# Hash-masked attention, gated convolution and Fourier mixing on one core: zero products on all 128 rows, GpSimd's tables later, heads 2 and 3 loaded sooner and rounded by VectorE, finer waits in the Fourier part

## The chip, the cores and the metric

The kernel is one program on one core of a Trainium2 chip. The metric is its device time in microseconds (us); the time of a kernel is the median of several runs. One execution was recorded by the hardware profiler, and all rows below are from it. TensorE (PE) multiplies matrices; VectorE (DVE), ScalarE (ACT) and GpSimd (POOL) work element by element; SyncE (SP) starts nearly all the transfers (DMAs). Each engine takes its instructions strictly in the order of the program and stands still at a wait on a semaphore until that is met; whatever stands behind it waits too.

## The reference, cut to what matters

Three parts follow each other, in float32, for 2 batches of 768 rows and 512 channels (8 heads of 64):

```python
# attention, per head: a key is seen by a query only if their 6-bit hashes agree
q_bits, k_bits = q @ proj > 0, k @ proj > 0
scores = where(q_bucket == k_bucket, (q @ k.T) / 8, -1e9)
x = softmax(scores) @ v                      # (2, 768, 512) after the heads are joined
# gate
gate = sigmoid(causal_conv5(x, conv_w))
x = (gate * (x @ w_val)) @ w_out
# Fourier mixing and a feed-forward part
u = x + real(fft(fft(x, axis=1), axis=2))
un = (u - mean(u)) / sqrt(var(u) + 1e-6)
out = u + maximum(un @ w_ch1, 0) @ w_ch2
```

## The kernel before, in words

**High and low parts.** TensorE multiplies a rounded 32-bit form. To keep precision most operands are split: `hi` is the rounded value, `lo` is the rounded remainder, and a product is made of three (hi*hi, lo*hi, hi*lo). The roundings are made by ACT as a rule, the remainders by DVE or POOL. `product` (line 1323 of the profile) issues nearly every matmul of the kernel, so that line says little by itself; the operands' names tell the stage.

**Attention, 0 to about 262 us.** There are 16 heads with 6 units each; a unit `i` is the score tile of 128 queries against all 768 keys of a head. The loop over `i` starts at -5, and every engine runs the same loop with its own share of it, so that the order of the code is the order on the engine. At `i`, PE makes the scores of unit `i+4` (`scores`; two products for each half of the keys, from the stacked tiles `a1q`, `a1k`, `a2q`, `a2k`); DVE takes the row maximum of unit `i+4` (`neg_max`); ACT makes the exponentials of unit `i+3` (`exps`, tile `probs`). For each two units PE turns `probs` (`turn_probs`, line 1399), ACT and DVE split the turned tiles (`turned_hi`, `turned_lo`; `pa`, `pb`, `pc`), and PE multiplies them with the values `v` (`weigh_v`, lines 1417 to 1424).

A pair of heads is hashed together by twelve products (`hash_pair`); DVE turns the signs into 0 and 1 (`sign_bits`), ACT scales them (`scale_kbits`), and SP carries them into the stacked tiles (`stack_bits`). The stacked tiles of heads 0 and 1 are made in a prologue of their own. Heads 2 and 3, the first pair of the loop's own pattern, go this way: SP loads `qk_raw` (`load_qk`), POOL scales it (`scale_qk`, line 601), ACT rounds it (`hi_qk`, line 734, at `i` = 0 and 1), POOL makes the remainder (`lo_qk`, line 606, at `i` = 1 and 2), and PE hashes at `i` = `HASH_1` = 3. The score tiles of the loop share two pairs of PSUM banks in turn (`RING`): a unit's scores can't start before the exponentials of the second use before it have been taken.

**Gate, about 262 to 324 us.** `values` makes x @ w_val for half a batch at a time; DVE multiplies it with the gate (`gate_value`, tile `gv`), ACT rounds it (`g_hi`), DVE makes the remainder (`lo_gv`, line 1092, tile `g_lo`), and `output` multiplies it with w_out; the second `output` of batch 0 needs all eight `g_lo`. In the same stretch POOL does the last head's `scale_x` (line 627, tile `xT`), three memsets, and the remainders of four tables for the Fourier part (`lo_table`, line 666, `wb_lo`). DVE goes on with the remainders `x_lo` of batch 1, the last convolution and the first folds of rows.

**Fourier part, about 324 to 380 us.** For each batch, `along_sequence` (four pieces, `spectra`) is followed on ACT and DVE by the split spectrum (`hi_seq`, `lo_seq`, tiles `pq_t_hi`, `pq_t_lo`), and by `along_channels` for six row tiles `t`. Each of these ends with a small zero product: `u0t` (channel 0, set apart by `fold_zero` on DVE, tiles `y_raw`, `y_parts`) times the constant row `zero_row`. DVE adds the result to the rows (`add_mixed`, `y<-y,psum`) and gathers statistics. Tile `t` waits until `add_mixed` has emptied its banks. Between the tiles of batch 1 PE turns the normed rows (`turn_un`; `un` is made by `normed`, line 1230); its third turn reuses a bank that `lo_un` (line 1238, `unt_lo`) must have read.

**Feed-forward, about 380 to 655 us.** Dense products on PE; the first needs all three `unt_lo`.

Of the kernel before, what the change touches and what calls it, by code (L numbers as in the profile page):

```python
# [13 lines left out]
P = 128  # L14
# [3 lines left out]
NH = B * H  # L18
# [11 lines left out]
RAWS = 4  # L30
# [10 lines left out]
HASH_1 = 3  # L41
# [83 lines left out]
def build(nc, qk, v, proj, conv_w, w_a, w_b, w_1, w_2, ident_in, pen_in, out):  # L125
    ctx = ExitStack()
    with ctx:
# [284 lines left out]
        def _(sp):  # L412
# [67 lines left out]
            stack(1)  # L480
            load_v(0)
            stack_bits(1)
            load_qk(2)
            load_qk(3)
# [58 lines left out]
        def _(pool):  # L543
# [74 lines left out]
            def scale_x(n):  # L618

                par, slot = n % 2, n // 2  # L620
                rows = slice(par * D, (par + 1) * D)
                pool.wait_ge(rec_loaded[par], 16 * (slot + 1))
                pool.wait_ge(sums_ready, HT * (n + 1))
                if par:
                    pool.wait_ge(wa_split, min(NH, n + 2))
                by_query = lambda ap: ap.rearrange("r (p t) -> r p t", t=T)
                pool.tensor_tensor(by_query(xT[rows, slot * S:(slot + 1) * S]), sums[rows, :].rearrange("r (t p) -> r p t", t=T),  # L627
                                   by_query(rec_b[rows, :]), ALU.mult).then_inc(x_ready, 1)
# [86 lines left out]
        def _(act):  # L715
# [3 lines left out]
            def hi_qk(n):  # L719

                if n < 2:
                    act.wait_ge(qk_loaded[n], 16)
                    act.wait_ge(pen_loaded, 16)
                    act.activation(qk_hi[n][:, :], qk_raw[n][:, :], ACT.Copy, scale=pencol[:, 1:2]).then_inc(qk_hi_ready, 1)
                    return
                if n >= RAWS:
                    act.wait_ge(qk_loaded[n % RAWS], 16 * (n // RAWS + 1))
                    act.activation(qk_raw[n % RAWS][0:D, :], qk_raw[n % RAWS][0:D, :], ACT.Copy, scale=SCALE).then_inc(qk_scaled, 1)  # L728
                act.wait_ge(qk_scaled, n - 1)
                act.wait_ge(hashed, n // 2)  # L730
                if n == 2:
                    act.wait_ge(first_rows, 2)
                act.wait_ge(set_loaded[(n - 2) % SETS], set_count(n - 2))
                act.copy(qk_hi[n % 2][:, :], qk_raw[n % RAWS][:, :]).then_inc(qk_hi_ready, 1)
# [80 lines left out]
            for i in range(FIRST, UNITS + 4):  # L815
# [14 lines left out]
                if i % (2 * T) == 8 and 1 < pair + 2 < NPAIR or i == 0:  # L830
                    hi_qk(2 if i == 0 else 2 * (pair + 2))
                if i % (2 * T) == 10 and 1 < pair + 2 < NPAIR or i == 1:
                    hi_qk(3 if i == 1 else 2 * (pair + 2) + 1)
# [159 lines left out]
        def _(dve):  # L993
# [12 lines left out]

            def first_bits():
# [101 lines left out]
            for i in range(FIRST, UNITS + 4):  # L1109
# [12 lines left out]
                if i % 2 == 1 and 0 <= i < UNITS:  # L1122
                    turned_lo(i // 2, 1)
                if hash_at(i) is not None:
                    sign_bits(hash_at(i))
# [141 lines left out]
            fold_tile(1, 5)  # L1267
            fold_zero(1)
            for t in range(2, T):
                add_mixed(0, t)  # L1270
# [48 lines left out]
        def _(pe):  # L1319
# [198 lines left out]
            def along_channels(b, t):  # L1518

                if b == 0 and t >= 2:  # L1520
                    pe.wait_ge(u_step, 2 * (t - 1))
                if b > 0:
                    pe.wait_ge(u_step, 2 * (T * b + t - 2))
                bank = channel_banks(b, t)
                for m in range(CM):
                    if t == 0:
                        pe.wait_ge(seq_lo_ready, 2 * (len(SEQ) * b + 3 + m))
# [5 lines left out]
                if t == 0:  # L1533
                    pe.wait_ge(u0_lo_ready, 2 * (b + 1))
                pe.matmul(psum[:, bank, 0:NC_], u0t[0:D, t * P:(t + 1) * P], zero_row[0:D, :], start=False, stop=True).then_inc(ch_done, 1)  # L1535
# [39 lines left out]
            for t in range(T):  # L1575
# [126 lines left out]
```

## Time and profile before

| | us |
|---|---|
| median of 3 runs | 655.6 (655.25 to 656.67) |
| the profiled execution | 657.0 |
| its span, first to last instruction | 655.2 |
| PE busy in it | 628.0 |

The profiled execution's own time is 1.8 us more than its span. In timeline rows the first number is the start in us from the span's start, the second the duration in us, then engine and line, the operation, what is written and what is read, and the count; a bracket holds the idle time of the engine just before and what ended it. "SPq" rows are the issue of a transfer, not the transfer itself.

### The profile page before, as it was taken

Reading aid. Unit: us, or ns where it says so; the run is one execution under the profiler, and the core shown is the slowest. Engines: PE = TensorE matmul, PEld = TensorE weight load, DVE = VectorE, ACT = ScalarE, POOL = GpSimd, SP = SyncE. Lnnn points to the kernel's source line nnn. Section 1 sums busy time; section 2 is a strip of 40 time slices with the busy share of each in tenths; the row PEclk is TensorE's granted clock in tenths of the full one; section 3 lists DMA queues with packets and bytes.
Section 4 is the critical chain, followed back from the end, with each engine's and each line's share of the span. In section 5 each row is a group of like instructions: output and inputs, shape, how many; then the busy total and the mean of one; then the engine's idle time right before and its main releaser. Section 6 shows DMA issues by size and latency. Waiting matters only on the chain.

```text
span 655.2 us, 10226 instructions
## 1 busy us (share of the span) xinstructions
PE 628.0 (96%) x3684; PEld 577.6 (88%) x3684; DVE 370.9 (57%) x607; ACT 321.6 (49%) x629; POOL 214.6 (33%) x231
## 2 busy tenths in 40 slices
PE   5699999999999999989999999999999999999997
PEld 4589998989898989979988899899999998999996
DVE  6467889889898888795656886212321232221112
ACT  5588889797978798645344643321211121111110
POOL 0724263657565678163136574320000000000000
PEclk9899999999999999989999999999999999999999
DMA  8835565656665533100050530001000100010001
GB/s 206 225 99 158 125 166 117 165 123 164 146 164 126 137 80 107 35 0 1 2 189 5 192 130 1 1 0 49 1 0 0 48 0 0 0 49 1 0 1 48
DMA packets 36841, 50.16 MB, mean 77 GB/s; under 512 B 18304, under 2 KB 20608, under 8 KB 36800
## 3 DMA queue, kind: packets, MB, share of 16 engines
q1 hardware_dynamic: 36720, 49.43, 27.6%
q8 instruction: 24, 0.39, 0.2%
q10 hardware_dynamic: 80, 0.20, 0.1%
q14 instruction: 17, 0.14, 0.1%
HBM read 24.99 MB, written 3.19 MB: 43 GB/s over the span
## 4 chain that ended last, share of the span: by engine, by line
PE 80%; ACT 8%; issue 4%; DVE 3%; DMA 2%; POOL 1%; SPq 1%; ACTq 0%; DVEq 0%; POOLq 0%
PE psum L1323 63%; PE psum L1399 6%; PE psum L1424 4%; ACT probs L760 3%; PE psum L1417 2%; PE psum L1418 2%; DVE g_lo L1092 1%; ACT qk_raw L728 1%; ACT pb_hi L769 1%; PE psum L1547 1%; DMA qk_raw<-in_qk 1%; POOL qk_lo L606 1%; DMA a2k<-hash_bits 0%; PE psum L1535 0%; ACT pc L769 0%
## 5 line engine op out<-in xcount | busy, mean ns | idle before, releaser
L1292 DVE SCALAR_TENSOR_TENSOR h_lo<-psum,h_hi 128x384 fp32r<-128x384 f32 x64 | 35.7, 558 | 170.4 <-ACT h_hi L975 170.4
L975 ACT ACTIVATE h_hi<-psum 128x384 fp32r<-128x384 f32 x64 | 31.5, 491 | 177.2 <-PE psum L1323 177.2
L1030 DVE TENSOR_REDUCE neg_max<-psum 128x1 f32<-128x770 f32 x96 | 91.1, 952 | 8.5 <-PE psum L1323 7.2
L760 ACT ACTIVATE probs<-psum,neg_max 128x768 f32<-128x768 f32 x96 | 86.7, 904 | 4.5 <-DVE neg_max L1030 3.3
L1323 PE MATMUL psum<-a1k,a1q 128*128 128x384 f32 x192 | 77.0, 401 | 11.3 <-ACT probs L760 11.2
L1323 PE MATMUL psum<-unt_hi,w_hi 128*128 (+1 forms) x256 | 87.0, 340 | 0.0
L1323 PE MATMUL psum<-unt_lo,w_hi 128*128 (+1 forms) x256 | 86.2, 337 | 0.0
L1323 PE MATMUL psum<-unt_hi,w_lo 128*128 (+1 forms) x256 | 86.0, 336 | 0.0
L1323 PE MATMUL psum<-w_lo,h_hi 128*128 128x512 f32 x192 | 75.9, 395 | 0.0
L1323 PE MATMUL psum<-w_hi,h_lo 128*128 128x512 f32 x192 | 75.8, 395 | 0.0
L1323 PE MATMUL psum<-w_hi,h_hi 128*128 128x512 f32 x192 | 74.7, 389 | 0.0
L1399 PE MATMUL psum<-ident,probs 128*128 128x128 f32 x576 | 72.0, 275 | 0.9 <-ACT probs L760 0.9
L627 POOL TENSOR_TENSOR xT<-sums,rec_b 64x768 f32<-64x768 f32 x16 | 35.8, 2236 | 104.3 <-DMA rec_b<-rec_dram 77.5
L1399 PEld LDWEIGHTS psum<-ident,probs 128*128 128x128 f32 x576 | 67.1, 142 | 3.3 <-ACT probs L760 1.2
L1323 PE MATMUL psum<-a2k,a2q 96*128 96x384 f32 x192 | 65.8, 343 | 0.0
L1323 PEld LDWEIGHTS psum<-a1k,a1q 128*128 128x128 f32 x192 | 37.1, 193 | 19.2 <-ACT probs L760 14.0
L1323 PEld LDWEIGHTS psum<-unt_hi,w_hi 128*128 128x128 f32 x256 | 48.2, 188 | 2.4
L1323 PEld LDWEIGHTS psum<-unt_hi,w_lo 128*128 128x128 f32 x256 | 48.1, 188 | 2.2
L1424 PE MATMUL psum<-pc,v 128*128 128x256 f32 x192 | 49.3, 379 | 0.0
L1323 PEld LDWEIGHTS psum<-unt_lo,w_hi 128*128 128x128 f32 x256 | 48.0, 188 | 0.0
L1323 PEld LDWEIGHTS psum<-w_lo,h_hi 128*128 128x128 f32 x192 | 36.0, 188 | 7.6
L1323 PEld LDWEIGHTS psum<-w_hi,h_lo 128*128 128x128 f32 x192 | 36.0, 188 | 6.1
(150 smaller groups left out, 1371.8 us busy)
## 6 DMA issues: line engine op xcount, KB each, us to landing
w_raw<-in_w SPq DMA_DIRECT2D x8, 1024.0 KB, 7.7
qk_raw<-in_qk SPq DMA_DIRECT2D x16, 384.0 KB, 5.3
a1k<-qk_hi SPq DMA_DIRECT2D x31, 192.0 KB, 3.3
a2q<-qk_hi SPq DMA_DIRECT2D x16, 192.0 KB, 3.5
a2k<-qk_lo SPq DMA_DIRECT2D x16, 192.0 KB, 3.8
v<-in_v SPq DMA_DIRECT2D x16, 192.0 KB, 4.3
rec_b<-rec_dram SPq DMA_DIRECT2D x16, 192.0 KB, 3.7
out<-y SPq DMA_DIRECT2D x12, 256.0 KB, 2.1
```

The lines of the kernel that those rows point to most:

```text
L606: pool.tensor_tensor(qk_lo[n % RAWS][:, :], qk_raw[n % RAWS][:, :], bits(qk_hi[n % 2][:, :]), ALU.subtract).then_inc(qk_lo_ready, 1)
L627: pool.tensor_tensor(by_query(xT[rows, slot * S:(slot + 1) * S]), sums[rows, :].rearrange("r (t p) -> r p t", t=T), by_query(rec_b[rows, : ...
L728: act.activation(qk_raw[n % RAWS][0:D, :], qk_raw[n % RAWS][0:D, :], ACT.Copy, scale=SCALE).then_inc(qk_scaled, 1)
L760: act.activation(halves(probs[u % PBUF][:, :]), ring("s", u), ACT.Exp, bias=neg_max[:, col:col + 1], accum_out=den[:, col:col + 1]).then_i ...
L975: act.activation(h_hi[:, (j % 2) * HALF:(j % 2 + 1) * HALF], psum[:, j % 2, 0:HALF], ACT.Relu).then_inc(h_hi_ready, 1)
L1030: dve.tensor_reduce(neg_max[:, col:col + 1], psum[:, bank:bank + 2, 0:HALF + 1], AX.XY, ALU.max, negate=True).then_inc(max_done, 1)
L1292: dve.scalar_tensor_tensor(h_lo[:, half], psum[:, j % 2, 0:HALF], 0.0, bits(h_hi[:, half]), ALU.max, ALU.subtract).then_inc(h_lo_ready, 1)
L1323: mm = pe.matmul(dst, lhs, rhs, start=first and n == 0, stop=last and n == len(pairs) - 1)
L1399: mm = pe.transpose(psum[:, T_BANK + b, at_:at_ + P], probs[(2 * g + m % 2) % PBUF][:, kt * P:(kt + 1) * P], ident[:, :])
L1417: pe.matmul(dst, vs[par][:, w], hi[:, m * QW:(m + 1) * QW], start=b == 0 and m == 0, stop=False)
L1418: pe.matmul(dst, vs[par][:, w], lo[:, m * QW:(m + 1) * QW], start=False, stop=False)
L1424: mm = pe.matmul(dst, v1[par][:, w], buf[:, m * QW:(m + 1) * QW], start=False, stop=b == 2 and m == 1)
```

## The change

Five edits are made at once. SP issues the loads of heads 2 and 3 ahead of the first load of `v` and the hash bits of head 1. DVE, not ACT, rounds these two heads, at `i` = 1 and 2, and PE hashes them one unit later (`HASH_1` = 4). POOL's last `scale_x`, with the memsets and the four tables behind it, waits until all eight `g_lo` of batch 0 are made. The zero product takes all 128 rows of `u0t` and `zero_row` (the added rows of `u0t` hold zeros) in place of 64. And in the Fourier part `add_mixed(0, 2)` goes ahead of `fold_zero(1)`; the first two tiles of batch 1 wait for the half of the spectrum that they read, and their products are interleaved by the channel block `m`.

```diff
-HASH_1 = 3
+HASH_1 = 4
...
             stack(1)
+            load_qk(2)
+            load_qk(3)
             load_v(0)
             stack_bits(1)
-            load_qk(2)
-            load_qk(3)
             load_v(1)
...
                 rows = slice(par * D, (par + 1) * D)
+                if n == NH - 1:
+                    pool.wait_ge(g_lo_ready, 2 * CT)
                 pool.wait_ge(rec_loaded[par], 16 * (slot + 1))
...
-                if i % (2 * T) == 8 and 1 < pair + 2 < NPAIR or i == 0:
-                    hi_qk(2 if i == 0 else 2 * (pair + 2))
-                if i % (2 * T) == 10 and 1 < pair + 2 < NPAIR or i == 1:
-                    hi_qk(3 if i == 1 else 2 * (pair + 2) + 1)
+                if i % (2 * T) == 8 and 1 < pair + 2 < NPAIR:
+                    hi_qk(2 * (pair + 2))
+                if i % (2 * T) == 10 and 1 < pair + 2 < NPAIR:
+                    hi_qk(2 * (pair + 2) + 1)
...
+            def hi_qk(n):
+
+                dve.wait_ge(qk_scaled, n - 1)
+                dve.wait_ge(hashed, n // 2)
+                dve.wait_ge(first_rows, 2)
+                dve.wait_ge(set_loaded[n - 2], set_count(n - 2))
+                dve.tensor_copy(qk_hi[n % 2][:, :], qk_raw[n][:, :]).then_inc(qk_hi_ready, 1)
...
+                if i in (1, 2):
+                    hi_qk(i + 1)
                 if hash_at(i) is not None:
...
+            add_mixed(0, 2)
             fold_zero(1)
-            for t in range(2, T):
+            for t in range(3, T):
                 add_mixed(0, t)
...
-                for m in range(CM):
+                for m in parts:
                     if t == 0:
-                        pe.wait_ge(seq_lo_ready, 2 * (len(SEQ) * b + 3 + m))
+                        pe.wait_ge(seq_lo_ready, 2 * (len(SEQ) * b + 2 + m) + (1 if b > 0 else 2))
+                    if b > 0 and t == 2:
+                        pe.wait_ge(seq_lo_ready, 2 * len(SEQ) * (b + 1))
...
-                pe.matmul(psum[:, bank, 0:NC_], u0t[0:D, t * P:(t + 1) * P], zero_row[0:D, :], start=False, stop=True).then_inc(ch_done, 1)
+                if CM - 1 in parts:
+                    if t == 0:
+                        pe.wait_ge(u0_lo_ready, 2 * (b + 1))
+                    pe.matmul(psum[:, bank, 0:NC_], u0t[:, t * P:(t + 1) * P], zero_row[:, :], start=False, stop=True).then_inc(ch_done, 1)
...
-            for t in range(T):
+            for m in range(CM):
+                for t in range(2):
+                    along_channels(1, t, range(m, m + 1))
+            turn_un(0, 0)
+            for t in range(2, T):
                 along_channels(1, t)
```

On DVE at the start of the attention, from `i` = 1 on (the third row is `turned_lo(0, 1)`; `qk_hi_109` and `qk_hi_110` are the two buffers of rounded heads, `hash_bits` is `sign_bits(1)`), the rows before are

```order
L1030 TENSOR_REDUCE neg_max<-psum 128x1
L1036 SCALAR_TENSOR_TENSOR pb_lo_84<-psum,pb_hi_82 128x512
L1030 TENSOR_REDUCE neg_max<-psum 128x1
L1036 SCALAR_TENSOR_TENSOR pa_lo_81<-psum,pa_hi_79 128x512
L1030 TENSOR_REDUCE neg_max<-psum 128x1
L1036 SCALAR_TENSOR_TENSOR pb_lo_85<-psum,pb_hi_83 128x512
L1022 TENSOR_SCALAR hash_bits<-psum,pencol 128x768
```

and now

```order
L1037 TENSOR_REDUCE neg_max<-psum 128x1
L1043 SCALAR_TENSOR_TENSOR pb_lo_84<-psum,pb_hi_82 128x512
L1012 CAST qk_hi_109<-qk_raw_103 128x768
L1037 TENSOR_REDUCE neg_max<-psum 128x1
L1043 SCALAR_TENSOR_TENSOR pa_lo_81<-psum,pa_hi_79 128x512
L1012 CAST qk_hi_110<-qk_raw_104 128x768
L1037 TENSOR_REDUCE neg_max<-psum 128x1
L1043 SCALAR_TENSOR_TENSOR pb_lo_85<-psum,pb_hi_83 128x512
L1053 TENSOR_TENSOR sums<-psum,half_x_99 64x256
L1037 TENSOR_REDUCE neg_max<-psum 128x1
L1043 SCALAR_TENSOR_TENSOR pa_lo_80<-psum,pa_hi_78 128x512
L1029 TENSOR_SCALAR hash_bits<-psum,pencol 128x768
```

so that two roundings stand ahead of the maxima of units 6 and 7, and the signs stand three rows later.

On PE, the hash of heads 2 and 3 begins right behind the scores of unit 7 in the kernel before,

```order
L1323 MATMUL psum<-a1k_70,a1q_67 128x384
L1323 MATMUL psum<-a2k_76,a2q_73 128x384
L1323 MATMUL psum<-qk_hi_109,ph_hi 128x384
L1323 MATMUL psum<-qk_lo_107,ph_hi 128x384
L1323 MATMUL psum<-qk_hi_109,ph_lo 128x384
```

and now behind the third turn of `probs`:

```order
L1409 MATMUL psum<-ident,probs_115 128x128
L1409 MATMUL psum<-ident,probs_116 128x128
L1333 MATMUL psum<-qk_hi_109,ph_hi 128x384
L1333 MATMUL psum<-qk_lo_107,ph_hi 128x384
L1333 MATMUL psum<-qk_hi_109,ph_lo 128x384
```

Ten products with `v`, the scores of unit 8 and twelve turns moved from behind the hash to ahead of it.

On DVE in the Fourier part of batch 0, behind the last two folds, the kernel before has `fold_zero(1)` and then `add_mixed(0, 2)`:

```order
L1139 TENSOR_TENSOR fold<-y 128x512 x2
L1148 TENSOR_TENSOR y_raw<-y 128x3
L1149 TENSOR_TENSOR y_raw<-y 128x3
L1152 CAST y_parts<-y_raw 128x6
L1154 TENSOR_TENSOR y_parts<-y_raw,y_parts 128x6
L1175 TENSOR_TENSOR y<-y,psum 128x257
L1176 TENSOR_TENSOR y<-y,psum 128x255
```

and now

```order
L1148 TENSOR_TENSOR fold<-y 128x512 x2
L1184 TENSOR_TENSOR y<-y,psum 128x257
L1185 TENSOR_TENSOR y<-y,psum 128x255
L1187 BN_STATS stats<-y 128x6
L1188 BN_STATS stats<-y 128x6
L1157 TENSOR_TENSOR y_raw<-y 128x3
L1158 TENSOR_TENSOR y_raw<-y 128x3
L1161 CAST y_parts<-y_raw 128x6
L1163 TENSOR_TENSOR y_parts<-y_raw,y_parts 128x6
```

so that the four rows of `fold_zero` stand between the additions of tiles 2 and 3.

## Rows read from the trace of the kernel before

**Rows 1.** The page, part 1: busy us, share of the span, instructions.

```profile
PE 628.0 (96%) x3684; PEld 577.6 (88%) x3684; DVE 370.9 (57%) x607; ACT 321.6 (49%) x629; POOL 214.6 (33%) x231
```

**Rows 2.** The chain that ended last, 0 to 50 us: start, us, what.

```profile
14.34 3.91 DMA qk_raw<-in_qk
18.38 2.88 POOL qk_raw L601 x2
...
27.83 2.32 PE psum L1323 x12
...
31.10 0.88 PE psum L1424 x4
...
33.44 0.98 PE psum L1323 x4
34.42 1.31 PE psum L1399 x12
```

**Rows 3.** Timeline of the attention's start.

```profile
6.40 0.56 DVE L1082 CAST a1k<-qk_hi 64x768 fp32r<-64x768 f32 x1
...
11.95 0.93 SPq L425 DMA_DIRECT2D v<-in_v  x1
...
19.12 0.68 DVE L1036 SCALAR_TENSOR_TENSOR pb_lo<-psum,pb_hi 128x512 fp32r<-128x512 f32 x1
19.88 0.83 ACT L734 CAST qk_hi<-qk_raw 128x768 fp32r<-128x768 f32 x1 [2.14 <-POOL qk_raw L601]
...
21.75 0.66 PE L1323 MATMUL psum<-a1k,a1q 128*128 128x384 f32 x1 [3.54 <-ACT probs L760]
```

**Rows 4.** Timeline of the gate, 276 to 288 us, three engines.

```profile
276.41 2.26 POOL L627 TENSOR_TENSOR xT<-sums,rec_b 64x768 f32<-64x768 f32 x1 [13.86 <-issue]
280.07 8.80 POOL L666 TENSOR_TENSOR wb_lo<-wb_raw,wb_hi 128x836 fp32r<-128x836 f32 x4
...
279.69 0.55 DVE L1092 TENSOR_TENSOR g_lo<-gv,g_hi 128x384 fp32r<-128x384 f32 x1
283.13 3.90 DVE L1092 TENSOR_TENSOR g_lo<-gv,g_hi 128x384 fp32r<-128x384 f32 x2
...
282.04 0.33 PE L1323 MATMUL psum<-x_lo,wa_hi 128*128 128x384 f32 x1
287.09 0.50 PE L1323 MATMUL psum<-wa_hi,g_hi 128*128 128x512 f32 x1 [1.95 <-DVE g_lo L1092]
```

**Rows 5.** Windows: engines' busy us (instructions), PE's clock, DMA share, GB/s.

```profile
287.09:291.53 4.44, 4.44 (x13) 3.50 (x13) 4.44 (x4) 0.08 (x1) 1.78 (x1) 0.62 0.00 0
```

**Rows 6.** Timeline of PE around one zero product.

```profile
340.33 0.28 PE L1323 MATMUL psum<-wb_hi,pq_t_lo 128*128 128x256 f32 x1
340.45 0.28 PE L1323 MATMUL psum<-wb_lo,pq_t_hi 128*128 128x256 f32 x1
340.66 0.38 PE L1535 MATMUL psum<-zero_row,u0t 64*128 64x258 f32 x1
340.97 0.39 PE L1323 MATMUL psum<-wb_hi,pq_t_hi 128*128 128x258 f32 x1
341.19 0.28 PE L1323 MATMUL psum<-wb_hi,pq_t_lo 128*128 128x258 f32 x1
```

**Rows 7.** Timeline of the Fourier part, batch 0: DVE and PE.

```profile
350.97 1.14 DVE L1154 TENSOR_TENSOR y_parts<-y_raw,y_parts 128x6 fp32r<-128x6 f32 x1
...
352.83 0.39 PE L1323 MATMUL psum<-wb_hi,pq_t_hi 128*128 128x258 f32 x1 [0.54 <-DVE y L1176]
```

**Rows 8.** Timeline of the Fourier part, batch 1: DVE and PE.

```profile
367.94 4.03 DVE L1230 TENSOR_SCALAR un<-un,muvar,rstd 128x512 f32<-128x512 f32 x3
378.85 0.67 DVE L1238 TENSOR_TENSOR unt_lo<-psum,unt_hi 128x512 fp32r<-128x512 f32 x1
...
368.08 0.39 PE L1323 MATMUL psum<-wb_hi,pq_t_hi 128*128 128x258 f32 x1 [0.74 <-DVE pq_t_lo L1160]
380.12 0.44 PE L1323 MATMUL psum<-unt_hi,w_hi 128*128 x1
```

More of the change, by code:

```diff
@@ L725, in hi_qk @@
                     return
-                if n >= RAWS:
-                    act.wait_ge(qk_loaded[n % RAWS], 16 * (n // RAWS + 1))
-                    act.activation(qk_raw[n % RAWS][0:D, :], qk_raw[n % RAWS][0:D, :], ACT.Copy, scale=SCALE).then_inc(qk_scaled, 1)
+                act.wait_ge(qk_loaded[n % RAWS], 16 * (n // RAWS + 1))
+                act.activation(qk_raw[n % RAWS][0:D, :], qk_raw[n % RAWS][0:D, :], ACT.Copy, scale=SCALE).then_inc(qk_scaled, 1)
                 act.wait_ge(qk_scaled, n - 1)
                 act.wait_ge(hashed, n // 2)
-                if n == 2:
-                    act.wait_ge(first_rows, 2)
                 act.wait_ge(set_loaded[(n - 2) % SETS], set_count(n - 2))
@@ L1516, in spectra, with along_channels @@
                 along_sequence(b, 3)
[L1518 to L1523, printed above, removed]
+            def along_channels(b, t, parts=range(CM)):
+                if 0 in parts:
+                    if b == 0 and t >= 2:
+                        pe.wait_ge(u_step, 2 * (t - 1))
+                    if b > 0:
+                        pe.wait_ge(u_step, 2 * (T * b + t - 2))
                 bank = channel_banks(b, t)
-                for m in range(CM):
+                for m in parts:
                     if t == 0:
-                        pe.wait_ge(seq_lo_ready, 2 * (len(SEQ) * b + 3 + m))
+                        pe.wait_ge(seq_lo_ready, 2 * (len(SEQ) * b + 2 + m) + (1 if b > 0 else 2))
+                    if b > 0 and t == 2:
+                        pe.wait_ge(seq_lo_ready, 2 * len(SEQ) * (b + 1))
                     for a, base, cols in ((0, WB_COS, NC_), (1, WB_SIN, NS_)):
@@ L1532, in along_channels @@
                                 first=m == 0, last=a == 1 and m == CM - 1)
-                if t == 0:
-                    pe.wait_ge(u0_lo_ready, 2 * (b + 1))
-                pe.matmul(psum[:, bank, 0:NC_], u0t[0:D, t * P:(t + 1) * P], zero_row[0:D, :], start=False, stop=True).then_inc(ch_done, 1)
+                if CM - 1 in parts:
+                    if t == 0:
+                        pe.wait_ge(u0_lo_ready, 2 * (b + 1))
+                    pe.matmul(psum[:, bank, 0:NC_], u0t[:, t * P:(t + 1) * P], zero_row[:, :], start=False, stop=True).then_inc(ch_done, 1)
             def turn_un(r, t):
```

## The prediction

> **What bounds the kernel now.** I read the page first: PE is busy for 628.0 of 655.2 us [rows 1]. Only 27 us are idle, so a gain has to come from PE's waits, from stretches at half clock, or from PE steps that get shorter. I then read the chain of waits and the timelines at the three places that the edits touch, and look in each for what ends last.
>
> *The start.* The load of head 2 is issued at 14.34 and lands 3.91 later. POOL scales at 18.38, and from there the chain stays on POOL until PE's hash at 27.83, 2.32 long [rows 2]. Meanwhile ACT stands for 2.14 at its first rounding until POOL has scaled, then rounds for 0.83; the exponentials queue behind it, and PE's scores of unit 6 wait 3.54 for them, until 21.75 [rows 3]. Behind the hash (30.15) come the products with v until 31.98, a wait of 1.46 for the next exponentials, the scores of unit 8 (0.98) and the turns (1.31); unit 9 begins at 35.73 [rows 2].
>
> *The gate.* PE's last value product starts at 282.04, the second output at 287.09 after 1.95 of waiting for `g_lo`. One `g_lo` takes 0.55 between two POOL operations, but two of them take 3.90 beside the tables, which POOL runs without a gap from 280.07 to 288.87 [rows 4]. The wait has a second price: from 287.09 to 291.53 the granted clock averages 0.62 [rows 5], since it stands at its lower level, 1.2 GHz, for most of that stretch.
>
> *The Fourier part.* PE is nearly dense, but for 0.54 and 0.74 of waits for DVE [rows 7, 8] and a gap around each zero product [rows 6].
>
> **The change, part by part.** Loads sooner: SP issues them at 11.95, where `v` stood, so they may land sooner by 0 (the queue is full either way) to 2.39 [rows 2, 3]. POOL's chain behind them has no slack, so the hash's data would be ready at 27.83 to 25.44. `v` comes two issues later, which POOL's scaling, ahead of the split of `v`, hides.
>
> Rounding on DVE: the same number of columns in half the rows took DVE 0.56 [rows 3]. It stands behind `pb_lo`, which ends at 19.80; head 2's scaling, half of 2.88 after 18.38, ends at 19.82 even if nothing lands sooner, so DVE hardly waits there. Behind the two roundings stand the maxima of units 6 and 7, and behind those ACT's exponentials. Each costs from 0.56 to 0.56 plus one POOL operation, if it can't run beside one as `g_lo` couldn't; I take one such block, which the hash, still to come, hides.
>
> ACT loses 2.14 of standing and 0.83 of work, so unit 6 could start at 21.75 - 2.97 = 18.8. Head 1's bits are behind the loads now, two issues of at most 0.93 later; I take 19.3, with 18.8 and 20.7 as bounds. From there PE has, at the prices of rows 2, scores 0.98, turns 1.31, scores 0.98, products with `v` 1.83, scores 0.98, turns 1.31: the hash at 26.7. POOL is ready by then if the loads land 1.1 sooner, which I assume, since `v` and two transfers of bits are no longer ahead of them. The hash ends at 29.0 and unit 9 follows, at 35.73 before: **6.7** won. The bounds are 5.6 (hash at 27.83, its successors done before it) and 7.2 (unit 6 at 18.8). Late next are the bits of heads 2 and 3: DVE's signs, ACT's scaling and SP's two issues must be through before unit 12, three units after the hash; DVE and ACT stand idle for them, so I charge nothing, and each us that they are late would cost one.
>
> POOL later: `gv`, its rounding and the remainder follow PE's last value product. With 282.37 as its end, 0.55 each for `gv` and `g_lo` and as much for ACT's rounding, the last `g_lo` is there at about 284.1; PE needs it at 287.09 - 1.95 = 285.1. So the 1.95 go, and with them the half clock, (1 - 0.62) x 4.44 = 1.7: **3.6**. POOL now runs `xT` (2.26), the memsets (1.40, from 278.67 to 280.07) and the tables (8.80) from 284.1 to 296.6, in place of 288.87. What they block next is DVE's `x_lo`, convolution and first folds: 7.7 more of POOL's reading is three to four table operations, each of which lets one DVE operation through, so up to 4 are lost, from a start that is 2.9 earlier. DVE comes to the value stage of batch 1 about 1 later than before while PE comes 3.6 sooner; PE's first half of that stage needs nothing of DVE's and hides it. Bounds: 2 (the clock falls elsewhere) and 3.8.
>
> The rule that speaks against this edit is in the Trainium skill, SBUF — State Buffer, section "Who interferes with whom": a VectorE instruction with two inputs in SBUF shares a read interface with GpSimd instructions that read SBUF, and whichever starts first holds it while the other blocks. The two `g_lo` in 3.90 agree with it [rows 4]. By the rule at its strictest DVE gets in only when the tables are done; that is the second rival.
>
> Zero products: a normal product starts 0.12 after the one before it; around the zero product the steps are 0.21, 0.31 and 0.22 [rows 6]. On 128 rows it should cost 0.12, so 0.38 is won by each of twelve; the lower bound is 0. Beside this row stands the Trainium skill's TensorEngine Tiling (Array Packing), section "Key Properties": a change of tiling mode drains the engine. By that rule a 64-row product changes the mode and a 128-row one doesn't, and the gap goes whole.
>
> How much of it arrives is DVE's affair. In batch 0 two products ahead of the last output bring 0.76. `add_mixed(0, 2)` is no longer behind `fold_zero`, so tile 4's 0.54 wait goes. But `fold_zero` is now ahead of `add_mixed(0, 3)`, which tile 5 needs: DVE's work up to there is the same in another order, so tile 5 can come sooner only by the 0.76 that the folds come sooner, more or less one block such as `y_parts` suffered, six columns in 1.14 [rows 7]. That is 0 to 1.9; I take 0.7, and tile 5's own 0.38: **1.1**.
>
> In batch 1 the finer waits free at most the 0.74 and a little, and the zero products 6 x 0.38. But DVE works without a gap from the norming at 367.94 to the last `unt_lo` at 378.85 + 0.67 = 379.52, and PE starts the feed-forward at 380.12, for which it needs that `unt_lo` [rows 8]. None of DVE's rows there changes. So batch 1 can win 0.6 at most, and I take **0.55**. PE will stand instead ahead of its third turn of `un`.
>
> The sum: 6.7 + 3.6 + 1.1 + 0.55 = 12.0. Against the profiled execution's own 657.0 that is 645.0; the median lies 1.4 below that execution, so **643.6**.
>
> **The rivals.** *The loads land no sooner*: the queue moves as many bytes. POOL sets the hash at 27.83 and the start wins 5.6: 644.7. For it: 3.91 from issue to landing is a full queue.
>
> *The tables starve DVE*: DVE waits for POOL's end at 296.6 instead of slipping in; `x_lo`, convolution and folds come some 5 later than I reckon, and batch 1's outputs wait for `g_lo` as batch 0's did. The 3.6 are given back: 647.2. Against it: the two `g_lo` both got through within 3.90, with tables running on both sides.
>
> *DVE is not the bound in the Fourier part*: PE's own savings arrive whole, 12 x 0.38 + 0.54 + 0.74 = 5.8 in place of 1.65: 639.4. For it: POOL's blocks fall differently when the order shifts; against it: the dense rows of DVE.
>
> *DVE stands at its first rounding*: the one that ends slower. The maxima, and through them exponentials and scores, wait there as ACT's exponentials did before. Every us by which head 2's scaling ends after 19.8 costs one, and from 12.0 on, an end after 31.8, the kernel is slower; at 2 us beyond it, 657.6. For that the load would have to take over 15 from 11.95, against 3.91 in the row.
>
> *128 rows cost what 64 did*: 0.76 + 0.38 less: 644.7.
>
> **How the numbers follow.** My forecast has a chance of 0.55, with 641.5 to 645.5 as its own range (the bounds of the start, the clock and the blocks). The loads landing no sooner have 0.10, starved DVE 0.12, the whole Fourier gain 0.13, 128 rows as dear as 64 0.04, and DVE at its rounding 0.06, half of it ending within 0.2%. A difference of 0.2% (1.3 us) is about what a measurement of this kernel tells from none. So faster 0.94, same 0.03, slower 0.03. The range 639.0 to 648.0 leaves out the last rival and part of the whole Fourier gain, and takes in both bounds of every other term.
>
> **What would show it.** Right: the scores of unit 6 near 19.3 and the hash near 26.7, with unit 9 directly behind it; no wait and no clock below 1 at the second output of batch 0; tables ending near 296.6 minus the start's gain; the zero product 0.12 from its neighbours; a wait of about 1 ahead of the third `un` turn. Wrong: a DVE wait at either rounding, a hash after 27.8, PE waiting for `g_lo` in batch 1, or half clock at a new place, where the idle time that is moved within the Fourier part is the likeliest cause.

## The result and the profile after

The changed kernel takes 649.22 us (median of 4 runs, 647.92 to 650.0) against 656.13 for the kernel before in the same session: a ratio of 0.9886, 95% interval 0.9873 to 0.9900. It is faster by 6.9 us where the prediction's sum said 12.0 (643.6 is 12.5 below 656.13), and 1.2 us above the top of the predicted range. The profiled execution of after took 650.0 with a span of 648.2, so 7.0 less than the one of before on both counts. It is the slowest of its four (649.59, 648.85 and 647.92 are the others), as are the profiled executions of experiments 1, 2, 9 and 11 among theirs, so times of stages there are those of executions that lie 0.8 to 2.2 us above the medians. Part 1 of its page, which answers to [rows 1]:

```profile
PE 622.7 (96%) x3684; PEld 575.6 (89%) x3684; DVE 375.9 (58%) x609; ACT 320.7 (49%) x627; POOL 216.9 (33%) x231
```

PE is busy for 5.3 us less (among it the zero products and the gate's half clock) and idle for 1.7 us less. To see where the 7.0 us come from, I read the start of each stage on PE in both timelines. The last column is what has been won up to there; a term of the sum is the step from one line to the next.

| PE begins | before | after | won so far |
|---|---|---|---|
| scores of unit 6 | 21.75 | 20.07 | 1.68 |
| hash | 27.83 | 27.20 | 0.63 |
| unit 9 (unit 8 behind the hash before, ahead of it after) | 35.49 | 29.38 | 6.11 |
| unit 12, the first of head 2 | 42.50 | 38.88 | 3.62 |
| value products of batch 0 | 261.85 | 258.68 | 3.17 |
| value products of batch 1 | 302.43 | 295.41 | 7.02 |
| spectra of batch 0 | 324.58 | 318.83 | 5.75 |
| spectra of batch 1 | 356.69 | 349.92 | 6.77 |
| feed-forward | 380.12 | 373.12 | 7.00 |

So the start won 6.1 and lost 2.9 of it again by the end of the attention; the gate won 3.85; 1.27 went ahead of the spectra of batch 0; the Fourier part won 1.02 and 0.23.

**The start.** First the chain that ended last, followed in order of time (start us, us, what), then SP's timeline in the kernel before and now, then PE's:

```profile
27.20 2.35 PE psum L1333 x12
...
29.58 1.03 DVE hash_bits L1029
...
30.63 0.85 ACT hash_bits L751
...
32.10 6.74 DMA a2k<-hash_bits
...
38.88 0.97 PE psum L1333 x4
```

```profile
30.04 1.14 SPq L418 DMA_DIRECT2D qk_raw<-in_qk  x2
...
36.88 0.55 SPq L453 DMA_DIRECT2D a2q<-hash_bits  x1
```

```profile
29.65 1.12 SPq L418 DMA_DIRECT2D qk_raw<-in_qk  x2
31.50 0.55 SPq L453 DMA_DIRECT2D a2q<-hash_bits  x1
32.10 0.58 SPq L454 DMA_DIRECT2D a2k<-hash_bits  x1
```

```profile
20.07 0.45 PE L1333 MATMUL psum<-a1k,a1q 128*128 128x384 f32 x1 [1.22 <-DMA a2k<-hash_bits]
27.20 0.41 PE L1333 MATMUL psum<-qk_hi,ph_hi 128*128 128x384 f32 x1 [0.29 <-POOL qk_lo L606]
38.88 0.44 PE L1333 MATMUL psum<-a1k,a1q 128*128 128x384 f32 x1 [2.24 <-DMA a2k<-hash_bits]
```

The rows show that signs, scaling and issue follow the hash without a pause, as the prediction wanted, and that then a transfer of 96 KB takes 6.74 us to land. SP has issued 768 KB of q and k of heads 4 and 5 within 2.5 us ahead of it. PE stands 2.24 for it, and restarts at the lower clock: by windows, the granted clock averages 0.79 from 36 to 44.

**The gate.** Timelines of POOL, DVE and PE, which answer to [rows 4], and behind them three rows of DVE in the kernel before:

```profile
281.10 2.26 POOL L629 TENSOR_TENSOR xT<-sums,rec_b 64x768 f32<-64x768 f32 x1 [22.14 <-DVE g_lo L1099]
284.77 9.71 POOL L668 TENSOR_TENSOR wb_lo<-wb_raw,wb_hi 128x836 fp32r<-128x836 f32 x4
...
281.12 9.25 DVE L1086 TENSOR_TENSOR x_lo<-xT,x_hi 128x768 fp32r<-128x768 f32 x4
290.29 2.35 DVE L1075 TENSOR_SCALAR gate<-xT,conv_c 128x768 f32<-128x768 f32 x1
292.67 5.78 DVE L1078 SCALAR_TENSOR_TENSOR gate<-xT,conv_c,gate 128x767 f32<-128x767 f32 x4
...
315.96 0.50 PE L1333 MATMUL psum<-wa_hi,g_hi 128*128 128x512 f32 x1 [0.96 <-DVE g_lo L1099]
```

```profile
286.95 5.34 DVE L1079 TENSOR_TENSOR x_lo<-xT,x_hi 128x768 fp32r<-128x768 f32 x4
...
292.86 4.17 DVE L1071 SCALAR_TENSOR_TENSOR gate<-xT,conv_c,gate 128x767 f32<-128x767 f32 x4
...
304.74 0.56 DVE L1104 TENSOR_TENSOR gv<-gate,psum 128x384 f32<-128x384 f32 x1 [6.50 <-PE psum L1323]
```

PE no longer stands at batch 0's second output, and the granted clock is 1.00 from 270 to 300. But DVE's `x_lo` and convolution take 17.3 us from 281.12 to 298.45, where the same operations took 10.1 in the kernel before (286.95 to 297.03), and PE stands 0.96 for `g_lo` at batch 1's third output. Before, DVE stood 6.50 for PE ahead of its first `gv` of batch 1; now it doesn't stand there.

**The Fourier part.** PE around a zero product, which answers to [rows 6]; then DVE and PE, which answer to [rows 7, 8]:

```profile
334.70 0.28 PE L1333 MATMUL psum<-wb_lo,pq_t_hi 128*128 128x256 f32 x1
334.82 0.28 PE L1549 MATMUL psum<-zero_row,u0t 128*128 128x258 f32 x1
334.94 0.28 PE L1333 MATMUL psum<-wb_hi,pq_t_hi 128*128 128x258 f32 x1
```

```profile
345.72 1.15 DVE L1161 CAST y_parts<-y_raw 128x6 fp32r<-128x6 f32 x1
346.91 0.64 DVE L1163 TENSOR_TENSOR y_parts<-y_raw,y_parts 128x6 fp32r<-128x6 f32 x1
361.09 4.05 DVE L1239 TENSOR_SCALAR un<-un,muvar,rstd 128x512 f32<-128x512 f32 x3
...
348.26 0.39 PE L1333 MATMUL psum<-wb_hi,pq_t_hi 128*128 128x258 f32 x1 [1.50 <-DVE y L1185]
368.76 0.63 PE L1561 MATMUL psum<-ident,un 128*128 128x128 f32 x4 [1.10 <-DVE unt_lo L1247]
373.12 0.43 PE L1333 MATMUL psum<-unt_hi,w_hi 128*128 x1 [0.65 <-DVE unt_lo L1247]
```

The zero product now starts 0.12 from both neighbours. What PE saves it mostly spends waiting: 1.50 at batch 0's tile 5 and, in batch 1, 0.75 at tile 3 (at 365.85), 1.10 at the third turn and 0.65 ahead of the feed-forward, each time for DVE.

### The profile page after: what moved, and what is told of

Same layout as the page of the kernel before. It is cut to its first block, busy times and chain, and to the rows that moved or that the text cites. A ratio compares the mean times of both kernels' runs of the same rounds, so it can differ in the third digit from the quotient of the medians.

```text
span 648.2 us, 10229 instructions
## 1 busy us (share of the span) xinstructions
PE 622.7 (96%) x3684; PEld 575.6 (89%) x3684; DVE 375.9 (58%) x609; ACT 320.7 (49%) x627; POOL 216.9 (33%) x231
## 4 chain that ended last, share of the span: by engine, by line
PE 75%; ACT 8%; DVE 7%; issue 4%; DMA 3%; POOL 2%; SPq 1%; ACTq 0%; DVEq 0%; POOLq 0%
PE psum L1333 59%; PE psum L1409 7%; PE psum L1434 4%; ACT probs L759 3%; PE psum L1427 2%; PE psum L1428 2%; DMA qk_raw<-in_qk 1%; DVE x_lo L1086 1%; ACT qk_raw L729 1%; DMA a2k<-hash_bits 1%; ACT pb_hi L768 1%; DVE gate L1078 1%; DVE fold L1148 1%; DVE g_lo L1099 1%; DVE un L1239 1%
```

## The experiments

Theory A: the start's missing us are the late bits of head 2, late because of what stands ahead of them in the transfer queue. Theories B and C: the 1.27 ahead of batch 1's outputs are `xT` and the tables running beside DVE. Theory D: the norming bounds batch 1 of the Fourier part, through POOL. Twelve runs were made to tell these, and some that came up on the way, from their rivals. A time is the median of 4 to 6 runs, a ratio goes against the kernel before on the same chip, and stages are read in the one profiled execution of each.

**1. Only the start** (of the diff: HASH_1, SP's order, the rounding on DVE).

> The kernel before with the edits of the start alone (HASH_1 = 4, loads of heads 2 and 3 ahead of v and head 1's bits, rounding of heads 2 and 3 on VectorE). Theory A, late bits: the traces show unit 9 of the scores 6.1 us sooner but unit 12 only 3.6 and the first value product 3.2, so this kernel should come 3.2 us below the one before, at about 652.9, with unit 12 near 38.9 and a wait there for head 2's bits of 2 to 2.5 us. Rival, the gain of the start arrives whole and the later edits lose it: about 6 us below, at 650, with no wait at unit 12.

652.15 us, ratio 0.9922 (0.9899 to 0.9946). The value stage begins at 258.96. PE's timeline:

```profile
38.64 0.44 PE L1330 MATMUL psum<-a1k,a1q 128*128 128x384 f32 x1 [2.14 <-DMA a2k<-hash_bits]
284.20 0.50 PE L1330 MATMUL psum<-wa_hi,g_hi 128*128 128x512 f32 x1 [1.95 <-DVE g_lo L1097]
```

The wait at unit 12 comes with the start's edits alone, and the gate's old wait is back. The time alone wouldn't decide it: the runs spread from 649.87 to 654.12, and the median is 4.4 below the kernel before on the same chip, between the 3.2 of theory A and the 6 of the rival. The wait and the start of the value stage do, for theory A.

**2. Bits ahead of the loads.**

```diff
-                if i % (2 * T) == 2 and 2 <= pair + 2 < NPAIR:
+                if i % (2 * T) == 2 and 3 <= pair + 2 < NPAIR or i == 6:
                     load_qk(2 * (pair + 2))
```

> The changed kernel with one thing moved: SP issues the q and k of heads 4 and 5 behind the hash bits of heads 2 and 3, not 1.85 us ahead of them. Theory A, the bits' transfers stand behind those 768 KB: they land within about 3 us of their issue near 32.1 (6.7 in the changed kernel), the wait of 2.24 at unit 12 goes and with it the slow restart behind it; 2.2 to 2.8 us faster than the changed kernel, 646.4 to 647.0. Rival 1, the copies of heads 2 and 3, issued from 21 to 29, fill the queue on their own: the landing stays near 6 us and the time near 649.2. Rival 2, heads 4 and 5 now come late and ScalarE stands for them: the wait shows at the exponentials some units later, and the time is 649 or more.

646.32 us, ratio 0.9839 (0.9817 to 0.9860), 2.9 below the changed kernel's first measurement and 1.9 below its second (experiment 11). SP's timeline, and the landing in the view of transfers (issue, count, KB each, median us from issue to landing):

```profile
33.06 0.59 SPq L454 DMA_DIRECT2D a2k<-hash_bits  x1
...
35.62 1.02 SPq L418 DMA_DIRECT2D qk_raw<-in_qk  x2
```

```profile
a2k<-hash_bits SPq DMA_DIRECT2D x1, 96.0 KB, 2.1
```

The same 96 KB land in 2.1 us in place of 6.74, nothing waits at unit 12, and the value stage begins at 256.20. Both rivals fall: the landing isn't near 6, and the time isn't 649. A rule of the Trainium skill, DMA: Bandwidth & Descriptors, section "Queues, rings and completion order", says that each transfer engine consumes the descriptors of a queue in ring order; the two landings, 6.74 and 2.1, agree with it.

**3. Without GpSimd's wait.**

```diff
-                if n == NH - 1:
-                    pool.wait_ge(g_lo_ready, 2 * CT)
                 pool.wait_ge(rec_loaded[par], 16 * (slot + 1))
```

> The changed kernel without the wait that holds GpSimd's last xT scaling and its tables behind batch 0's g_lo; the start and the Fourier edits stay. Theory A, the wait earned 3.85 us at batch 0's gate and gave 1.27 back ahead of batch 1's outputs, because the tables now slow VectorE's x_lo and convolution: 2.6 us slower than the changed kernel, about 651.8, with a wait of about 2 us and half clock at batch 0's second output and none ahead of batch 1's third output. Rival, the wait in batch 1 has another cause (VectorE is simply late there when TensorE comes sooner): it stays near 1 us, and the time is about 3.85 slower, 653.1.

650.39 us, ratio 0.9898 (0.9871 to 0.9924). DVE and PE at the gate:

```profile
281.80 5.34 DVE L1084 TENSOR_TENSOR x_lo<-xT,x_hi 128x768 fp32r<-128x768 f32 x4
...
281.94 0.50 PE L1331 MATMUL psum<-wa_hi,g_hi 128*128 128x512 f32 x1 [1.96 <-DVE g_lo L1097]
```

From the first value product to the feed-forward it takes 117.01 (256.69 to 373.70), the changed kernel 114.44: 2.57 more, where 2.6 was expected, and PE has no wait ahead of batch 1's third output. So the wait in GpSimd's order wins 3.85 and causes the loss of 1.27; the rival falls. The median says less than that, because this kernel's start went another way, to which experiment 11 comes back.

**4. Zero products on 64 rows.**

```diff
-u0t[:, t * P:(t + 1) * P], zero_row[:, :]
+u0t[0:D, t * P:(t + 1) * P], zero_row[0:D, :]
```

> The changed kernel with the zero products on 64 rows again. Theory A, VectorE bounds the Fourier part: of 12 x 0.33 us that TensorE takes longer only those arrive that stand ahead of batch 1's output (two, 0.66, through the folds) and tile 5's own, 0.33; 1.0 us slower than the changed kernel, about 650.2, with the wait ahead of tile 5 shorter by about 1 and that ahead of the third turn of un gone. Rival, TensorE bounds it: all 12 arrive, 4.0 us slower, 653.2.

649.72 us, ratio 0.9892 (0.9870 to 0.9915). From the first value product to the feed-forward: 115.58 (257.15 to 372.73), 1.14 more than the changed kernel, where 1.0 was expected and the rival 4.0. The wait at tile 5 falls to 0.55; that at the third turn falls only to 0.83, where it was expected to go. It also prices the rest of the Fourier edits. From batch 1's first value product to the feed-forward the kernel before takes 77.69 (302.43 to 380.12) and this one 78.85, of which 1.27 is the new wait for `g_lo`: 77.58 without it, so the finer waits and DVE's other order won 0.1, which single executions can't tell from nothing. (This kernel's start took the same other course as experiment 3's, so its median, near the changed kernel's, says less than these stages.)

**5. Only the tables held.** The wait moves from `scale_x` to just ahead of the tables, on top of experiment 2:

```diff
+            pool.wait_ge(g_lo_ready, 2 * CT)
             for p in range(WB_N):
                 lo_table(p)
```

> The kernel bits_first, with GpSimd's wait for batch 0's g_lo moved behind the last xT scaling and the memsets, so that it holds the tables alone. Theory B, of the 1.27 us lost ahead of batch 1's outputs the held xT is the part that matters: VectorE stands 0.67 for x_hi of the last channel tile and its first two x_lo run beside xT. xT now runs beside g_lo of batch 0, where VectorE has waits of 0.92 and 1.06 for TensorE that hide it. The wait ahead of batch 1's third output falls from 0.99 to under 0.3: 0.7 to 1.3 us faster than bits_first, 645.0 to 645.6. Rival, xT makes batch 0's last g_lo late instead: a wait at batch 0's second output and no gain, 646.3 or more.

645.75 us, ratio 0.9842 (0.9827 to 0.9857). **6. Tables behind the convolution**, the same with another wait:

```diff
-            pool.wait_ge(g_lo_ready, 2 * CT)
+            pool.wait_ge(conv_step, KCONV * NPAIR)
             for p in range(WB_N):
```

> The kernel bits_first, with GpSimd's tables held until VectorE's last convolution instead of batch 0's g_lo, and xT not held. Theory C, the tables cost VectorE as much as they overlap its operations, and the only room is where VectorE would stand for TensorE's first value products of batch 1, 6.5 us in the kernel before: x_lo and convolution then take 5.3 and 4.8 us in place of 9.25 and 8.1, and the wait ahead of batch 1's third output goes whole, 1.1 to 1.3 us faster than bits_first, about 645.1. Rival, the slowdown only moves to the folds and to g_lo of batch 1, which stand nearer to the third output: the wait stays near 1 us or grows, 646.3 or more.

645.41 us, ratio 0.9835 (0.9818 to 0.9852). DVE in experiment 5, then in experiment 6:

```profile
278.16 10.80 DVE L1085 TENSOR_TENSOR x_lo<-xT,x_hi 128x768 fp32r<-128x768 f32 x4
...
289.52 4.17 DVE L1077 SCALAR_TENSOR_TENSOR gate<-xT,conv_c,gate 128x767 f32<-128x767 f32 x4
```

```profile
277.85 3.56 DVE L1085 TENSOR_TENSOR x_lo<-xT,x_hi 128x768 fp32r<-128x768 f32 x4
...
281.98 4.17 DVE L1077 SCALAR_TENSOR_TENSOR gate<-xT,conv_c,gate 128x767 f32<-128x767 f32 x4
...
294.45 0.56 DVE L1110 TENSOR_TENSOR gv<-gate,psum 128x384 f32<-128x384 f32 x1 [5.30 <-PE psum L1332]
```

In both the wait for `g_lo` is gone. From batch 1's first value product to the feed-forward they take 76.43 and 76.41, against 77.71 in the changed kernel: 1.28 and 1.30 won. The medians, only 0.6 and 0.9 below experiment 2, overlap with it. Held until the convolution, the tables fall where DVE stands for PE, and DVE is through its convolution 7.5 us sooner than in experiment 5 (286.15 to 293.69); that earns no more, since PE sets the pace from there (DVE stands 5.30 for it). In experiment 6 `x_lo` and the convolution have neither `xT` nor the tables beside them and take 8.3 together (277.85 to 286.15). Experiments 3, 5 and 6 each remove PE's wait by moving GpSimd's work alone, so that work running beside DVE is shown to be its cause; how much of it is `xT`'s and how much the tables', theories B and C, the times don't tell.

**7. GpSimd's splits held until the norming is done**, on top of experiment 2:

```diff
             for chunk in range(W1_FIRST):
+                if chunk == HT:
+                    pool.wait_ge(un_ready, HT)
                 lo_w1(chunk)
```

> The kernel bits_first, with GpSimd's last nine splits of w_1 held until VectorE has normed the three tiles of batch 0. Theory D, VectorE bounds batch 1's Fourier part, and its norming takes 4.05 us for three operations only because GpSimd's splits run beside it without a gap: it falls to about 1.5, and the last unt_lo and the feed-forward come up to 2.5 us sooner (TensorE's waits there are 0.74, 1.10 and 0.63): 643.9 to 644.5. Rival, TensorE or ScalarE bounds that stretch, or the splits, 2.6 us later, are missed by the first feed-forward products: 646.3 or more.

645.43 us, ratio 0.9837 (0.9819 to 0.9854). DVE and PE:

```profile
357.55 1.45 DVE L1241 TENSOR_SCALAR un<-un,muvar,rstd 128x512 f32<-128x512 f32 x3
...
366.97 0.44 PE L1335 MATMUL psum<-unt_hi,w_hi 128*128 x1 [0.34 <-POOL w_lo L674]
371.81 0.49 PE L1335 MATMUL psum<-w_hi,h_hi 128*128 128x512 f32 x1 [0.39 <-issue]
```

The norming falls from 4.05 to 1.45, and from the spectra of batch 1 to the feed-forward it takes 20.57 in place of 23.18: 2.61 won, as expected. But 1.06 of it is lost behind the feed-forward's start (276.1 from there to the end, against 275.1): some 0.6 where `w_2`'s first split now stands behind nine of `w_1` and ends at about 371.6, just ahead of PE's first product with `w_2` (371.81), and the rest mostly at 384.78, where PE waits for a late `h_lo` of DVE's. The Trainium skill, SBUF — State Buffer, section "Who interferes with whom", counts such scalings among the operations that can take the interface shared with GpSimd for their whole duration; 4.05 against 1.45 agrees.

**8. Head 1's bits between the loads**, on top of experiment 2:

```diff
             load_qk(2)
+            stack_bits(1)
             load_qk(3)
             load_v(0)
-            stack_bits(1)
             load_v(1)
```

> The kernel bits_first, with head 1's hash bits issued between the loads of heads 2 and 3 instead of behind both and behind v. Theory A again, a transfer of 96 KB lands as late as what stands ahead of it in the queue: head 1's bits land about 1 us sooner, the wait at unit 6 falls from 1.69 to about 0.7 and the half clock behind it goes (the turns of 21.6 to 24.0 take 1.45 in place of 2.4); 0.7 to 1.9 us faster than bits_first, 644.4 to 645.6. Rival, head 3's load, later by two issues, makes the hash late by as much: no gain, 646.3.

647.2 us, ratio 0.9858 (0.9841 to 0.9875): 0.7 to 1.9 faster than experiment 2 was expected, and it is 0.9 slower, with overlapping intervals: no gain. PE:

```profile
19.36 0.41 PE L1333 MATMUL psum<-a1k,a1q 128*128 128x384 f32 x1 [0.57 <-ACT probs L759]
27.66 0.41 PE L1333 MATMUL psum<-qk_hi,ph_hi 128*128 128x384 f32 x1 [0.59 <-POOL qk_lo L606]
```

The wait for head 1's bits goes as expected, but the hash now waits for POOL: the rival, that head 3's later load sets the hash, holds.

**9. Rounding of heads 2 and 3 back on ScalarE**, on top of experiment 2 (the diff's pieces in ScalarE's and VectorE's parts up to `hi_qk(i + 1)` undone).

> The kernel bits_first with the rounding of heads 2 and 3 back on ScalarE; loads, bits and the hash's place stay. Theory F, the roundings on VectorE carried the larger part of the start's gain: ScalarE again stands until GpSimd has scaled head 2 (18.6, from 17.8) and rounds for 0.83 twice, with the exponentials behind it; the scores of unit 6 come at 21 to 22 instead of 20.0, with a wait for the exponentials, and the time is 1 to 2.5 us above bits_first, 647.3 to 648.8. Rival, head 1's bits (20.0) and GpSimd's remainders (27.1) set the pace whoever rounds: the same time as bits_first, 646.3.

646.37 us, ratio 0.9843 (0.9819 to 0.9868), the time of experiment 2. PE's scores of unit 6:

```profile
20.13 0.41 PE L1326 MATMUL psum<-a1k,a1q 128*128 128x384 f32 x1 [1.81 <-ACT probs L762]
```

Theory F falls. Unit 6 now waits 1.81 for the exponentials instead of 1.69 for head 1's bits, and starts at 20.13 instead of 20.02. (In its profile the value stage begins at 257.07, 0.9 later than in experiment 2's; the medians show no difference.)

**10. The loads late as well**, on top of experiment 9:

```diff
-            load_qk(2)
-            load_qk(3)
             load_v(0)
             stack_bits(1)
+            load_qk(2)
+            load_qk(3)
```

Only the hash's later place in PE's order and experiment 2's order are then left of the start.

> The kernel bits_act with the loads of heads 2 and 3 behind v and head 1's bits again, as before: of the start's edits only HASH_1 = 4 is left, with the later issue of heads 4 and 5. Theory H, the earlier loads carry the start's gain: GpSimd scales from 18.4 instead of 17.2, ScalarE rounds 1.2 later, unit 6 starts near 21.5 with a wait of about 3.3 for the exponentials, and the hash comes 1 to 2 us later than with the early loads: 647.4 to 648.4, against 646.4 for bits_act. Rival, the hash's later place in TensorE's order, with one more unit of scores ahead of it, is the whole gain: 646.4.

649.71 us, ratio 0.9901 (0.9885 to 0.9917): 3.3 above experiment 9 by the medians and 1.1 by the profiled executions' spans (647.7, 646.6), where 1 to 2 was expected; the median lies above that range. PE:

```profile
21.85 0.42 PE L1326 MATMUL psum<-a1k,a1q 128*128 128x384 f32 x1 [3.22 <-ACT probs L762]
```

Unit 6 starts 1.7 later and waits 3.22 for the exponentials, as it waited 3.54 before [rows 3]. The hash starts at 30.06, against 28.32 in experiment 9. So the earlier loads carry that part of the start's gain. Even so the value stage begins at 258.10 in place of 261.85, so the hash's later place, with experiment 2's order, is worth 3.75.

**11. The changed kernel again.**

> The changed kernel once more, unchanged. Theory G, its start has two courses, which differ only by how long unit 6 waits for head 1's bits: with 1.2 us TensorE keeps its full clock, the hash starts near 27.2, head 2's bits are issued at 31.5 behind the loads of heads 4 and 5 and unit 12 waits 2.2; with 1.7 or more the turns behind it run at half clock, the hash starts at 28.4 or later, the bits are issued 1.1 later, land sooner and unit 12 doesn't wait, and the value stage begins 1.5 to 2 us sooner. Executions then lie between 646.9 and 650, with the median between the earlier 649.2 and the 646.3 of bits_first. Rival, the earlier median holds and the runs agree within 0.3%.

648.26 us (647.56 to 650.5), ratio 0.9876 (0.9851 to 0.9900); PE waits at unit 12 once more:

```profile
38.93 0.44 PE L1333 MATMUL psum<-a1k,a1q 128*128 128x384 f32 x1 [2.72 <-DMA a2k<-hash_bits]
```

Half of theory G holds. Windows of 18 to 28 and 36 to 44 us (us, PE busy and instructions, granted clock, DMA share, GB/s), the changed kernel's first profile and then experiment 3's, whose code is the same up to the gate:

```profile
18.00:28.00 10.00, 8.49 (x59) 1.00 0.91 207
36.00:44.00 8.00, 5.76 (x29) 0.79 0.37 85
```

```profile
18.00:28.00 10.00, 8.19 (x46) 0.83 0.97 225
36.00:44.00 8.00, 7.65 (x53) 1.00 0.33 85
```

With half clock behind unit 6, the hash starts at 28.36, the bits are issued at 33.25 instead of 32.10 and land in 4.1 instead of 6.74, and nothing waits at unit 12; the value stage then begins at 256.69. Without it, the bits are late. That unit 6's wait decides between the two, as I had written, is wrong: with 1.57 to 1.88 us of waiting the clock fell in experiments 2 and 3 and not in 1, 5 and 6. What decides stays open.

**12. The three remedies together**: experiment 2, the tables held as in 5, the splits as in 7 with `lo_w2(0)` ahead of the last three, and on DVE

```diff
             add_mixed(0, 2)
+            add_mixed(0, 3)
             fold_zero(1)
-            for t in range(3, T):
+            for t in range(4, T):
```

> The kernel bits_first with three further moves: the tables alone are held (as in bits_hold), the last nine splits of w_1 wait for the norming with w_2's first split moved ahead of the last three of them, and VectorE adds tile 3 of batch 0 before fold_zero(1) instead of after it. Theories B and D: 1.28 us from the first, 2.61 less a delay of under 0.5 in the feed-forward from the second. Theory E for the third: tile 5's wait of 1.49 is the time of fold_zero's two slowed roundings (1.15 and 0.64), which nobody needs before the next spectrum is half done; it goes, and the spectrum and the norming behind it come as much sooner. Sum 5.0 below bits_first: 641.0 to 642.0. Rival, the next spectrum's zero part or VectorE's variances take over and the third move earns nothing: 642.5 to 643.0.

642.04 us (641.91 to 642.87), ratio 0.9781 (0.9757 to 0.9806): 6.2 below the changed kernel in the same session, and faster than both kernels. All of PE's waits between 340 and 480 (for what, us in total, times, longest), then DVE ahead of the longer one:

```profile
PE psum L1336 <- DVE h_lo L1305: 0.7, 1, 0.7
PE psum L1336 <- DVE pq_t_lo L1171: 0.5, 1, 0.5
```

```profile
380.02 1.20 DVE L1223 TENSOR_TENSOR rstd<-rstd 128x6 f32<-128x6 f32 x1
381.26 0.56 DVE L1305 SCALAR_TENSOR_TENSOR h_lo<-psum,h_hi 128x384 fp32r<-128x384 f32 x1
```

Tile 5's wait is gone. From batch 1's first value product to the feed-forward it takes 72.05 us (292.10 to 364.15), against 77.71 in the changed kernel and 77.70 in experiment 2: 5.65 won. From there to the end it takes 276.05, against 275.07 in experiment 2, so 0.98 is lost again, though `w_2`'s first split was moved ahead. Of that 0.74 is PE's wait for an `h_lo` (at 381.87), which stands on DVE behind batch 1's statistics: six-column operations that take up to 1.2 there, beside GpSimd's splits, which now run later. With it the time comes out just above the 641.0 to 642.0 that was expected.

## Why the prediction was wrong, step by step

**The start, 6.7 predicted, 3.17 found: the step that failed.** It is the sentence on the bits of heads 2 and 3, "DVE and ACT stand idle for them, so I charge nothing". Signs, scaling and issue went as fast as it says. What I left out is the last link, the landing: I priced neither the transfer nor what the move puts ahead of it. The earlier hash brings SP's issue of the bits from 6.8 us behind that of the loads of heads 4 and 5 (36.88 against 30.04) to 1.85 (31.50 against 29.65). By experiment 2 this costs 2.5 in the traces (258.68 against 256.20) and 1.9 to 2.9 in the medians, by which measurement of the changed kernel is taken. The half clock at a new place, one of the prediction's signs of being wrong, came here, behind the wait at unit 12 (0.79 from 36 to 44), and not within the Fourier part. With the bits ahead of the loads, the value stage begins 5.65 to 6.71 sooner than before (256.20 in experiment 2, 255.14 in 7), which is the predicted 5.6 to 7.2. Unit 6 came at 20.07, 0.8 later than my 19.3 and within its bounds: head 1's bits, behind the loads, made it wait 1.22. The loads landed 1.2 sooner (POOL scales at 17.18 against 18.38 [rows 2]), as assumed. But my price for the rounding on DVE, 2.97 taken from ACT, was no gain that the medians show once the loads came sooner: experiment 9 has the same time without it. Of the 3.5 that the start lacks, 0.6 is gone by unit 9 (the hash came at 27.20, not 26.7, and the 35.73 is the chain's number where the timeline of before has 35.49), 2.5 goes by unit 12, and 0.45 behind it.

**The gate, 3.6 predicted, 3.85 found: right,** wait and half clock both gone.

**"PE's first half of that stage needs nothing of DVE's and hides it", 0 charged, 1.27 found: the second step that failed.** I reckoned that the tables and `xT` cost DVE up to 4 us there; they cost 7.2 (17.3 against 10.1). Against the start of the value stage DVE is through its convolution 4.6 later than before (39.77 against 35.18), not 1, while PE came 3.85 sooner. Together that is 8.4, more than the 6.5 that DVE had stood there before; with the 1 and the 3.6 that I reckoned it would have fitted. The 1.27 is the wait of 0.96 and what follows it. The wait that came is the one named in the rival of the starved DVE, `g_lo` in batch 1, but it gave back a third of the gate's gain and not all of it.

**The Fourier part, 1.1 and 0.55 predicted, 1.02 and 0.23 found: right in kind.** The zero product went to 0.12 as forecast, DVE keeps most of it, and the third turn waits 1.10. The rival that all of PE's saving arrives is excluded by experiment 4. In batch 0 the agreement is partly luck. The folds did come 0.75 sooner, but two of `fold_zero`'s roundings were slowed (1.15 and 0.64) where one had been (1.14), so that from the start of the spectra `add_mixed(0, 3)` ended only 0.25 sooner than before (29.38 against 29.63). Tile 5 came 0.75 sooner even so, because before it hadn't waited for DVE, which had been done 0.55 ahead of it (354.21 against 354.76), a slack that I hadn't counted. And PE saved 0.28 to 0.38 on each of six products (a tile with its zero product took 1.82 or 1.93 and takes 1.54 or 1.55), and tile 5's wait, which I had put at the price of one block of `y_parts`, came to 1.50 with two blocks.

The sum found is 3.17 + 3.85 - 1.27 + 1.02 + 0.23 = 7.0. Of the 5.0 missing, the start has 3.5, the `g_lo` of batch 1 1.27 and the Fourier part 0.4, and the gate gave 0.25 more than predicted.

## What to carry to other kernels

When a step is brought forward, follow its result to the instruction that consumes it, and price the transfer on the way at what stands ahead of it in the queue by then: the order of issue that was harmless with 6.8 us between two transfers costs 2.5 with 1.85, and nothing waited with 2.9 to 3.0 (experiments 3 and 4). Work that slows another engine by running beside it is moved, not removed; it is free only where that engine stands anyway, and in a dense stretch its price is most of the overlap: `x_lo` and the convolution took 17.3 beside `xT` and the tables (12.0 of GpSimd's time), against 8.3 without them (experiment 6). And a saving on the busiest engine is worth no more than the slack of the engine that feeds it: here 1.1 of some 4 us (experiment 4), until the feeding engine's own delay (a norming beside GpSimd's splits, two roundings of six columns ahead of what PE waited for) was taken away.

## What the runs showed of the hardware

A transfer of 96 KB took 2.1 us from issue to landing where the 768 KB were issued behind it, 4.1 and 4.5 where they were issued 3.5 to 3.6 us ahead of it (experiments 3 and 4), and 6.6 to 6.9 where they were issued 2.0 to 2.7 ahead (the changed kernel twice, experiment 1). Three scalings of 128x512 on VectorE, with one tile as input, took 1.45 us alone and 4.05 beside a dense stream of GpSimd's two-input operations; four `x_lo` took 3.56 alone (experiment 6), 5.34 where the first overlapped the last table (the kernel before) and 9.25 to 10.80 beside the tables. And after waits of the same length, 1.57 to 1.88 us at the same place of the program, TensorE's granted clock fell in some executions (0.83 on average from 18 to 28 in experiment 3) and stayed at its full level (1.00 in experiments 1, 5 and 6) in others.
